# A fused attention and two-layer MoE kernel: x's quarters and the plain weights' low parts change engines

### Which function is being tuned?

```python
def reference(q, k, v, proj, moe_w_gate, moe_w_val, moe_w_out, moe2_w_in, moe2_w_out, moe2_alpha):
    # attention: batch 2, 8 heads, 768 rows, 64 columns; a score counts only where both rows hash to one bucket
    mask = q_bucket[:, :, :, None] == k_bucket[:, :, None, :]          # 6 sign bits of q @ proj, k @ proj
    scores = np.where(mask, 1 / 8 * np.matmul(q, k.transpose(0, 1, 3, 2)), -1000000000.0)
    attn = np.exp(scores - np.max(scores, axis=-1, keepdims=True))
    attn = attn / (np.sum(attn, axis=-1, keepdims=True) + 1e-09)
    x = np.matmul(attn, v).transpose(0, 2, 1, 3).reshape(1536, 512)
    g = x @ w_gate                                                      # 512 x 1536
    x = (g * (1.0 / (1.0 + np.exp(-g))) * (x @ w_val)) @ w_out          # 1536 x 512
    h = x @ w_in                                                        # 512 x 2048
    return (np.maximum(h, 0.0) + alpha * np.minimum(h, 0.0)) @ w_out2   # 2048 x 512
```

### What does the change do?

At the attention's end GpSimd makes two of x's four quarters, once the last row bias is there, and VectorE the other two. Ahead of the second batch VectorE makes the low parts of the two plain weight chunks, one between its copies of the output tiles 1 and 3 and one after them, and GpSimd makes the four quarters in one go. The first split gate chunk of the second batch is loaded ahead of the output's stores. In the first split pair ScalarE copies `u3` before it rounds the next pair's sums.

```diff
--- before.py
+++ after.py
@@ -306,6 +306,7 @@
         wlo_ok = sem("wlo_ok")
         up_ok = sem("up_ok")
         xq_ok = sem("xq_ok")
+        xd_ok = sem("xd_ok")
         xs_ok = sem("xs_ok")
         uthi_ok = sem("uthi_ok")
         utlo_ok = sem("utlo_ok")
@@ -649,7 +650,8 @@
                 for f in range(2, UP_PLAIN):
                     up(b, f, f % 2)
                 for i in range(FIRST_PAIR, UP_PAIRS):
-                    up_split(b, i, 0)
+                    if b == 0 or i > FIRST_PAIR:
+                        up_split(b, i, 0)
                     up_split(b, i, 1)
                 for m in range(KB // 2):
                     for n in range(4):
@@ -664,6 +666,7 @@
                 if b + 1 < B:
                     up(b + 1, 0, 0)
                     up(b + 1, 1, 1)
+                    up_split(b + 1, FIRST_PAIR, 0)
                 for t in range(NT):
 
                     if t % 2 == 0:
@@ -785,7 +788,9 @@
                 if p + 2 < PAIRS:
                     q_cut(p + 2)
             first_weights_lo(1)
-            for n in range(4):
+
+            pool.wait_ge(bias_ok, TILES)
+            for n in range(2):
                 x_full_quarter(0, n)
             widen(PAIRS - 1)
             for hf in range(2):
@@ -894,11 +899,9 @@
                     cut_w2_out(b, j)
                 if b + 1 < B:
 
-                    cut_w(w_count(b + 1, 0), 0)
-                    for n in range(2):
-                        x_full_quarter(b + 1, n)
-                    cut_w(w_count(b + 1, 1), 1)
-                    for n in range(2, 4):
+                    pool.wait_ge(out_ok, (BLOCKS - 1) * (b + 1))
+                    pool.wait_ge(glo_ok, 4 * BLOCKS * (b + 1))
+                    for n in range(4):
                         x_full_quarter(b + 1, n)
 
         @block.scalar
@@ -1224,13 +1227,16 @@
                         up_quarters(b, i + 1, 0)
                     up_copy(b, i, 1, "p5")
                     up_copy(b, i, 1, "u2")
+                    if i == FIRST_PAIR:
+                        up_copy(b, i, 1, "u3")
                     if more:
                         up_round_sums(b, i + 1, 0)
                         up_last_quarter(b, i + 1, 0)
                     else:
 
                         cut_w_hi(0, CHUNKS * b + UP_CHUNKS, uprod_ok, 7 * up_at(b, i, 1))
-                    up_copy(b, i, 1, "u3")
+                    if i > FIRST_PAIR:
+                        up_copy(b, i, 1, "u3")
                     if more:
                         up_quarters(b, i + 1, 1)
                 cut_w_hi(0, CHUNKS * b + UP_CHUNKS + 1, uprod_ok, 7 * up_at(b, UP_PAIRS - 1, 1))
@@ -1366,11 +1372,20 @@
                 elif kind == "R":
                     x_full(p, hf)
 
+            def x_full_quarter(n):
+
+                hi, lo = x_quarter(0, XQ_ORDER[n])
+                nc.vector.tensor_tensor(xs[n][:, :, :], hi.bitcast(fp32), lo.bitcast(fp32), ALU.add).then_inc(xd_ok, 1)
+
             def x_quarters_sum(b, name):
 
                 first, other = {"t1": (0, 1), "t3": (2, 0), "t2": (2, 1), "t4": (3, 2)}[name]
 
-                dve.wait_ge(xq_ok, 4 * b + {"t1": 2, "t3": 3, "t2": 3, "t4": 4}[name])
+                last = {"t1": 2, "t3": 3, "t2": 3, "t4": 4}[name]
+                dve.wait_ge(xq_ok, 2 + last if b > 0 else 2)
+                if b == 0 and last > 2:
+
+                    dve.wait_ge(xd_ok, last - 2)
                 n = UT_ORDER.index(name)
                 if b + n > 0:
 
@@ -1450,6 +1465,9 @@
             row_sums(PAIRS - 1)
             x_sum(GROUPS - 2)
             row_inverse(PAIRS - 1)
+
+            for n in range(2, 4):
+                x_full_quarter(n)
             x_sum(GROUPS - 1)
             for unit in LAST_UNITS:
                 other_unit(unit)
@@ -1460,6 +1478,13 @@
             dve.wait_ge(xlo_ok, X_DONE)
 
             dve.wait_ge(alpha_ok, 1)
+
+            def next_weights_low(b, c):
+
+
+                dve.wait_ge(whi_ok, w_count(b, c))
+                nc.vector.tensor_tensor(w_lo[:, c, :], w_raw[:, c, :], w_hi[:, c, :].bitcast(fp32),
+                                        ALU.subtract).then_inc(wlo_ok, 1)
 
             def first_gate(b, f):
 
@@ -1737,6 +1762,10 @@
 
                         dve.wait_ge(stored, 16 * NT * b)
                     nc.vector.tensor_copy(out_s[:, t, :], psum[:, t, :]).then_inc(out_dve, 1)
+                    if b + 1 < B and t == 1:
+                        next_weights_low(b + 1, 0)
+                if b + 1 < B:
+                    next_weights_low(b + 1, 1)
 
         @block.tensor
         def _(pe):
```

### What does the profiler show before the change?

How to read it: one execution, slowest core, us unless ns; L and a number is a source line. 1 busy time by engine, 2 the same in 40 slices (tenths; PEclk the granted TensorE clock), 3 DMA queues, 4 the chain that set the end, 5 groups by cost and what they waited for, 6 DMA issues and landing times.

```text
span 805.7 us, 12787 instructions
## 1 busy us (share of the span) xinstructions
PE 786.5 (98%) x4460; PEld 735.6 (91%) x4460; DVE 582.1 (72%) x1002; ACT 510.4 (63%) x1017; POOL 376.1 (47%) x330
## 2 busy tenths in 40 slices
PE   6999999999998999999999999999999999999998
PEld 5899999999977999999988888899999999888886
DVE  6999999999998888831387566559787028767564
ACT  4888888888887567652375565446676235665563
POOL 3342442442407866764543434186775545342411
PEclk8999999999999999999999999999999999999999
DMA  7854654653501022322313112231212232113102
GB/s 195 194 123 108 143 120 108 142 120 89 122 5 53 1 80 55 97 60 59 100 51 105 53 53 71 61 131 52 79 54 66 79 92 79 53 52 104 54 27 78
DMA packets 98750, 67.87 MB, mean 84 GB/s; under 512 B 31640, under 2 KB 86936, under 8 KB 98688
## 3 DMA queue, kind: packets, MB, share of 16 engines
q1 hardware_dynamic: 97056, 66.67, 31.1%
q10 hardware_dynamic: 1568, 0.39, 0.2%
q0 software_dynamic: 64, 0.00, 0.0%
HBM read 45.10 MB, written 3.15 MB: 60 GB/s over the span
## 4 chain that ended last, share of the span: by engine, by line
PE 83%; ACT 6%; DVE 6%; POOL 2%; issue 2%; DMA 0%; DVEq 0%; POOLq 0%; ACTq 0%
PE psum L1866 20%; PE psum L1868 20%; PE psum L1867 20%; PE psum L1762 9%; PE psum L1844 6%; PE psum L1823 3%; PE psum L1820 3%; ACT prob L939 3%; ACT pt_hi L913 2%; DVE xs L1378 1%; DVE ut_lo L1502 1%; POOL xs L760 1%; POOL w_lo L832 1%; DVE negmax L1312 1%; DVE pt_lo L1305 0%
## 5 line engine op out<-in xcount | busy, mean ns | idle before, releaser
L1305 DVE TENSOR_TENSOR pt_lo<-psum,pt_hi 128x384 fp32r<-128x384 f32 x192 | 97.4, 547 | 10.9 <-ACT pt_hi L913 9.8
L913 ACT ACTIVATE pt_hi<-psum 128x384 fp32r<-128x384 f32 x192 | 83.9, 488 | 33.7 <-PE psum L1762 30.6
L939 ACT ACTIVATE prob<-psum,rbias 128x768 f32<-128x768 f32 x96 | 95.8, 998 | 6.3 <-DVE rbias L1320 6.3
L1312 DVE TENSOR_REDUCE negmax<-psum 128x1 f32<-128x768 f32 x96 | 90.9, 947 | 0.3 <-PE psum L1823 0.2
L1762 PE MATMUL psum<-ident,prob 128*128 128x128 f32 x576 | 83.4, 282 | 7.7 <-ACT prob L939 7.5
L1762 PEld LDWEIGHTS psum<-ident,prob 128*128 128x128 f32 x576 | 64.5, 142 | 21.7 <-ACT prob L939 17.7
L843 POOL TENSOR_TENSOR w_lo<-w_out_raw,w_hi 128x512 fp32r<-128x512 f32 x32 | 45.3, 1436 | 72.8 <-ACT w_hi L1150 72.8
L1866 PE MATMUL psum<-w_hi,g_hi 128*128 128x512 f32 x192 | 76.1, 396 | 0.0
L1868 PE MATMUL psum<-w_hi,g_lo 128*128 128x512 f32 x192 | 75.8, 395 | 0.0
L1867 PE MATMUL psum<-w_lo,g_hi 128*128 128x512 f32 x192 | 75.7, 394 | 0.0
L832 POOL TENSOR_TENSOR w_lo<-w_raw,w_hi 128x1024 fp32r<-128x1024 f32 x18 | 43.4, 2417 | 60.2 <-ACT w_hi L964 60.2
(11 more groups left out here) (221 smaller groups left out, 2359.7 us busy)
## 6 DMA issues: line engine op xcount, KB each, us to landing
w_out_raw<-moe_w_out SPq DMA_DIRECT2D x32, 256.0 KB, 3.0
w_raw<-moe_w_in SPq DMA_DIRECT2D x32, 256.0 KB, 3.7
w_raw<-moe_w_gate SPq DMA_DIRECT2D x24, 256.0 KB, 3.3
w_raw<-moe_w_val SPq DMA_DIRECT2D x24, 256.0 KB, 3.3
w_raw<-moe_w_out SPq DMA_DIRECT2D x32, 192.0 KB, 2.7
ka<-tk_hi SPq DMA_DIRECT2D x30, 192.0 KB
raw_k<-k SPq DMA_DIRECT2D x16, 192.0 KB, 3.1
raw_v<-v SPq DMA_DIRECT2D x8, 384.0 KB, 3.3
```

The costliest lines, as they stand in the source:

```text
L913: nc.scalar.activation(pt_hi[:, at // GROUP % 2, 3 * hf:3 * hf + 3, t_cols(t)], u.rearrange("p (k n) -> p k n", k=3), ACT.Copy).then_inc(h ...
L939: nc.scalar.activation(prob[:, g % 2, :].rearrange("p (h n) -> p h n", h=2), psum[:, s0:s0 + 2, 0:HALF], ACT.Exp, bias=rbias[:, u, 0:1], s ...
L1305: nc.vector.tensor_tensor(pt_lo[part], u.rearrange("p (k n) -> p k n", k=3), pt_hi[part].bitcast(fp32), ALU.subtract).then_inc(lo_ok, 1)
L1312: nc.vector.tensor_reduce(negmax[:, u, 0:1], psum[:, s0:s0 + 2, 0:HALF], AX.XY, ALU.max, negate=True).then_inc(max_ok, 1)
```

### How long did it take before?

| | |
|---|---|
| median of 3 runs | 808.41 us (808.2 to 809.22) |
| profiled execution, its own time | 808.76 us |
| its span | 805.7 us |
| mean granted TensorE clock | 0.996 of full speed |
| TensorE busy | 786.5 us, 98% of the span |
| VectorE busy | 582.1 us, 72% |
| ScalarE busy | 510.4 us, 63% |
| GpSimd busy | 376.1 us, 47% |
| chain that ended last | PE 83%, ACT 6%, DVE 6%, POOL 2% |

### Faster or slower?

The edit hardly moved the run time (+0.15%).

The changed kernel takes 809.56 us, the median of 22 runs (807.78 to 812.15); the kernel before takes 808.40 us, also 22 runs (806.80 to 810.58). The ratio is 1.0015, with a 95% interval of 1.0008 to 1.0021: the change costs about 1.2 us, where 1.2 us of gain was forecast.

The account below looks back on a forecast made before the run. TensorE was taken to bound the kernel on both sides of the changed places. Gains of 1.2, 0.6 and 0.5 us less 1.4 us made 0.9 us, about 807.4 us; the prediction was 807.2 us, range 806.1 to 808.5.

Parts of the forecast that it names:

- the copy taken ahead on ScalarE: First split pair of each batch: copying u3 sooner ends a wait of TensorE, 0.5 us gained over both batches.
- The quarters at the attention's end: First batch: no quarter runs before the last bias; 1.0 us of TensorE idling back, 0.2 us from row sums, 1.2 us gained.
- The handover between the batches: Second batch: VectorE's low part waits out a quarter, TensorE waits 1.4 us; the low sums' wait goes, at most 0.6 us gained.
- The forecast's way to the other side: Between batches: VectorE shut out by two quarters in a row, again later; TensorE waits 3.3 us, time 809.4 us; no own chance.
- without the lockout: Second batch: if GpSimd's quarters don't shut VectorE out, the whole gain is 2.2 us, time 806.2 us.

### Why the prediction missed: the copy taken ahead on ScalarE

**The main cause.** The seven products of a pair are `p1` to `p7`. `u2` and `u3` are what stands in a bank of PSUM after `p6` and after `p7`; ScalarE copies each away, and TensorE's next product that needs the copy or the bank waits for it. In the first split pair of each batch the change lets ScalarE copy `u3` ahead of the rounding of the next pair's sums. That copy has to wait for `p7` of TensorE, and the rounding, which could start earlier, waits behind it. With this order alone in the kernel before, the kernel took 810.68 us against 808.66 us (ratio 1.0026, 1.0016 to 1.0035). With this order alone undone in the changed kernel, it took 806.92 us (ratio to before 0.9978, 0.9969 to 0.9987). The prediction had put the copy down as a gain of 0.5 us over both batches, because TensorE waited 0.3 us for it in each. This is the step that failed, and it is why the changed kernel is 1.2 us slower and not faster. The two small waits did go, but longer ones came: it cost 2.0 us where the order was put in alone, 2.6 us where it was undone, by the median times. In the one trace with the order alone it is 3.0 us (1.47 and 1.56 us in the two batches).

ScalarE's timeline of the kernel before shows what the order did. The row at 292.66 is the copy of `u3`, and L1053 rounds the sums:

```profile
291.38 1.06 ACT L1053 ACTIVATE w_hi<-sums 128x1024 fp32r<-128x1024 f32 x1 [1.01 <-POOL sums L825]
292.35 0.40 ACT L1044 ACTIVATE w_hi<-w_raw 128x256 fp32r<-128x256 f32 x1
292.66 0.47 ACT L1073 ACTIVATE psum<-psum 128x384 f32<-128x384 f32 x1
...
296.86 0.85 ACT L1017 ACTIVATE s_hi<-sf 128x768 fp32r<-128x768 f32 x1 [0.75 <-DVE sf L1539]
297.61 0.47 ACT L1073 ACTIVATE up_kept<-psum 128x384 f32<-128x384 f32 x1
297.98 0.48 ACT L1073 ACTIVATE psum<-psum 128x384 f32<-128x384 f32 x1
```

The same of the changed kernel, whose whole stream stands 1.11 us earlier at this point:

```profile
290.92 0.47 ACT L1076 ACTIVATE psum<-psum 128x384 f32<-128x384 f32 x1 [1.62 <-PE psum L1897]
291.30 1.05 ACT L1056 ACTIVATE w_hi<-sums 128x1024 fp32r<-128x1024 f32 x1
292.25 0.41 ACT L1047 ACTIVATE w_hi<-w_raw 128x256 fp32r<-128x256 f32 x1
...
297.20 0.84 ACT L1020 ACTIVATE s_hi<-sf 128x768 fp32r<-128x768 f32 x1 [2.66 <-DVE sf L1564]
297.95 0.47 ACT L1076 ACTIVATE up_kept<-psum 128x384 f32<-128x384 f32 x1
298.32 0.48 ACT L1076 ACTIVATE psum<-psum 128x384 f32<-128x384 f32 x1
```

The rounding starts at 291.30 where 290.27 was open to it (291.38 less 1.11). VectorE's low part of these sums stands next in the chain, here first before and then after:

```profile
292.48 1.23 DVE L1507 TENSOR_TENSOR w_lo<-sums,w_hi 128x1024 fp32r<-128x1024 f32 x1 [0.91 <-ACT w_hi L1053]
```

```profile
292.39 1.66 DVE L1532 TENSOR_TENSOR w_lo<-sums,w_hi 128x1024 fp32r<-128x1024 f32 x1 [1.90 <-ACT w_hi L1056]
```

It starts 1.02 us late and takes 0.43 us more; one of GpSimd's sums runs beside it, which is read off the timeline and wasn't tested by itself. VectorE then has a further low part, two sums and the results to do without a gap. ScalarE needs the last result for `s_hi`, and behind `s_hi` stand the copies of `p5` and `u2`. TensorE's product `p7` needs `u2`; before and after:

```profile
298.61 0.42 PE L1866 MATMUL psum<-ut_hi,w_hi 128*128 128x384 f32 x1
```

```profile
298.95 0.42 PE L1895 MATMUL psum<-ut_hi,w_hi 128*128 128x384 f32 x1 [1.42 <-ACT psum L1076]
```

It had no wait before and has one of 1.42 us now. The 1.02 and 0.43 us make the whole 1.45 us that ScalarE's copy of `u2` comes late (298.32 against 297.98 less 1.11). Perfetto Trace Analysis in the Trainium skill, section "Tensor Engine Instruction (MATMUL, LD_WEIGHTS)", calls the execution queues of ScalarE, VectorE and GpSimd strictly first in, first out. By that rule the rounding can't pass the copy, and the trace agrees: the rounding came 1.02 us late.

**The 0.5 us weren't there to win.** With the copy put behind the rounding of the sums, but ahead of the last quarter, the wait of 1.4 us did not appear and the time did not change (ratio 1.0008, 0.9998 to 1.0017). The product behind the copy began 0.31 us sooner, and the next pair's product `p7` lost it again: the copy of `u2` that it needs stood behind VectorE's results, and these hadn't moved. So even the harmless form of the step shows no value in the time.

**The quarters at the attention's end.** The step said 1.2 us: 1.0 us from a row bias of 1.59 us that would no longer sit beside GpSimd's quarter, and 0.2 us from row sums behind it. The size was right and so was the first cause. The bias took 0.16 us, and in the trace TensorE's last values came 1.26 us sooner: the shift, a TensorE instruction's start in one trace less the start of the same one in the trace of before, went from +0.14 us ahead of the changed part to -1.12 us. All but 0.07 us of it was there when TensorE transposed the last exponentials (a shift of -1.05 us), ahead of the row sums, so these weren't where the 0.2 us came from. With this part alone the kernel took 807.46 us against 808.66 us (ratio 0.9979, 0.9967 to 0.9991).

**The handover between the batches.** The step said 1.4 us of loss, because VectorE's first low part would wait out a quarter, and 0.6 us of gain behind it. The mechanism of the loss was right. The low part took 2.47 us beside the quarters and 1.22 us with them held back. SBUF — State Buffer in the Trainium skill, section "Who interferes with whom", says that a VectorE instruction with two inputs in SBUF contends with a GpSimd instruction that reads SBUF, and calls the ports that they share an exclusive lock. The traces agree: 2.47 against 1.22 us. The loss was 1.18 us (+0.34 to +1.52), somewhat less than said. What came back was under-priced. The wait for the low sums was 0.63 us of idle time by its row, but TensorE started 0.72 us sooner there (a shift from +1.74 to +1.02, with this part alone), and further steps of 0.1 to 0.3 us followed it. By the down projection 1.67 us had come back where 0.6 us was said; what releases the further steps wasn't traced. Alone, this part took 807.71 us against 808.66 us (ratio 0.9987, 0.9978 to 0.9996), where the step's own numbers gave a loss of 0.8 us. The span, from the first to the last instruction that the profile shows, is shorter than the time; of the gain only 0.3 us shows in the median spans (805.8 against 806.1 us), and the rest lies in the part of the time that the profile doesn't see. So that it is no loss is shown, and the size of the gain isn't.

**The sum.** In the traces the quarters alone, the handover alone and the order alone give -1.47, -0.55 and +3.20 us, together +1.18 us, and the changed kernel's trace gives +1.20 us. That they agree so closely is partly luck, as each is one execution: the median times of the three give -1.2, -0.95 and +2.0 us, together -0.1 us where +1.2 us was measured, and the median spans give +0.75 us where +1.5 us was measured. Each ratio carries an interval of some 0.8 us to either side, so the times can't settle whether the parts add up. They do settle the sign: with the order undone the kernel is faster than before, with it slower. The quarters were priced well; the handover was priced at 1.4 us of loss less 0.6 us of gain and came out as no loss; and the smallest term turned the sign. The forecast's way to the other side was a longer lockout of VectorE between the batches, which did not occur; it had no rival in which the copy taken ahead held up the work behind it.

Some of the forecast's figures are slightly off, and nothing hangs on them: 0.9 us off 808.41 us is 807.5 and not 807.4 us, without the lockout the gain is 2.3 and not 2.2 us, and four quarters in 7.19 us put the third one's end at 530.8 and not 531.0.

### What carries over to other kernels?

An instruction moved ahead in an in-order queue takes its wait with it. Before a move, ask what its wait ends on, when that is, and what of the instructions it passes was ready sooner; here 1.02 us of head start lost on ScalarE cost 1.5 us on TensorE in the trace. A short wait of the bounding engine is worth its length only if the next wait behind it has slack, so look at whether the next copy or result it needs would also come sooner. Where a change has several parts, price the small ones against their harm as carefully as the large ones.

### What did the runs show of the hardware?

- A VectorE operation of only 128x2 elements took 1.59 us beside a GpSimd addition of 1.8 us and 0.16 us without it: it ended with the other engine's instruction, within 0.1 us.
- The exclusion works both ways. GpSimd's four quarters took 7.19 us at the attention's end, where VectorE read mostly PSUM, and 8.22 us between the batches with the handover alone, where a low part of VectorE ran between them.
- Executions can stand over 2 us apart before the part in question begins: against the trace of before, TensorE's instruction at 246 was shifted in six other kernels, which had nothing changed up to there, by -0.52 to +1.65 us. Differences of 1 us are read from shifts within the trace and from many timed runs, not from two spans.
- An execution's time exceeded its span by 1.8 to 2.2 us or by 2.4 to 3.7 us. With the handover alone it was 1.8 to 1.9 us in all 11 executions, while in the kernel before it was 2.4 us or more in 17 of 33. A change can move this remainder, so a gain in the time need not be a gain in the engines' waits.
